# One parameter load in front, fewer warming products, and two chunks moved behind the slots' table in an attention and two-layer expert kernel

## The chip, the cores and the metric

The kernel runs on one core of a Trainium2 chip. A core has five engines that run side by side and meet at semaphores: TensorE (PE; matrix products into PSUM banks), VectorE (DVE), ScalarE (ACT), GpSimd (POOL) and SyncE (SP, which here only issues loads and stores). Each of SyncE, ScalarE and GpSimd has a DMA queue of its own. The metric is device time in microseconds, 576.02 us (median of 3 runs, 574.98 to 576.98).

## The reference

Linear attention, then two expert layers with a router each, all in fp32. 4 batches, 8 heads, 576 tokens, head size 64; 2304 tokens of width 512 after the attention; 8 experts with a hidden width of 1024 in both layers.

```python
kv = einsum('bhsd,bhse->bhde', k, v)
out = einsum('bhsd,bhde->bhse', q, kv)
x = out / sqrt(mean(out * out, -1) + 1e-6) * g_norm          # x: 2304 x 512

# layer 1: skip gate, top-1 expert, residual
active = x @ w_skip > 0
e = argmax(x @ w_gate); p = softmax(x @ w_gate)[e]
x[active] += p * (relu(x @ w1[e]) @ w2[e])

# layer 2: top-1 expert with room for 576 tokens each, no residual
e = argmax(x @ w_gate2); p = softmax(x @ w_gate2)[e]
out = p * (relu(x @ w1b[e]) @ w2b[e]) if kept else 0
```

## The kernel before

**Attention.** k, v and q come in a layout made on the host: `kin[b]` and `vin[b]` for each of the 4 batches, `qin[u]` for each pair of batches. SyncE issues their loads one after another, first the halves of batch 0, then batch 1, q of batches 0 and 1, k and v of batches 2 and 3, q of batches 2 and 3, then the first expert's `w1`. For each batch TensorE forms k^T v of all heads (`keys_values`, 80 records, L1175). ScalarE and VectorE each copy one half of it into `kvx[b]` (`kv_low`, L627; `kv_high`, L811), TensorE turns it (`turn_kv`, L1186), ScalarE copies the turned form to `kvt` (L634), TensorE multiplies it with `gw` (`gate_columns`, L1194), and VectorE copies the product (L817). In this way the routers' logits come out of the same products as the attention's outputs. `gw` are the gate weights times the norm's gains; VectorE makes it in its first two instructions (L806), which wait for all six parameter loads: `gates` (three loads), `gcol` (two) and `g8` (one; its tile is shown as `g` in the profile). All six are issued by ScalarE on its queue at the start.

**Tiles.** 18 tiles of 128 tokens follow (`outputs(t)`, L1209: 16 records into two of six banks, three tiles in flight). ScalarE squares (L640), VectorE sums (L821), ScalarE takes roots (L645), VectorE scales the tile before (L831) and its logits (L834, after which the banks are free) and every third tile sums the logits over heads (L842). GpSimd multiplies by the gains `g8` (L523), SyncE stores to `x_dram`. Batches 2 and 3 go between tiles: keys-values behind tiles 2 and 5, turning behind 3 and 6, gating behind 4 and 7. Behind tiles 0, 1 and 8 to 16 stand three warming products (`keep_warm`, L1161: a product of two constant matrices into a bank nobody reads; each gives two records), and between batch 0 and batch 1 stand 24.

**Layers.** VectorE computes the routing (`route`): the place of each token within its expert, then one-hot matrices `hot` (three pieces, L917) and `spread` (L910), from which TensorE makes the slots' table (`table`, L1255). With it GpSimd gathers the tokens of each expert (L551). Each expert is a run: `features` turns the rows (L1267), `up` (L1286, L1288) and `down`. Products are split in high and low parts. Tokens of layer 2's expert 0 that layer 1 leaves alone are computed ahead of layer 2's routing, in an extra run `early`: its first 192 such tokens in two tiles. Its second product is cut in 8 chunks for each tile (`early_soon`, L1366, L1367, L1372), which stand among layer 2's routing products (`offsets`, `table`); the rest (`early_late`) follows after the first run of layer 2.

TensorE, like every engine, takes its instructions in the order of the program.

Of the kernel before, what the change touches and what calls it, by code (L numbers as in the profile page):

```python
# [8 lines left out]
ALU = mybir.AluOpType  # L9
# [3 lines left out]
P = 128  # L13
# [3 lines left out]
BLOCK = 192  # L17


def build(nc, shape, q, k, v, g_norm, w_skip, w_gate, w1, w2, w_gate2, w1b, w2b, out):  # L20


    NB, NH, SEQ, HD = shape
    D = NH * HD
    N = NB * SEQ
    E, _, F = w1.shape
    KC, FC = D // P, F // P
# [6 lines left out]
    GH = 2 * E + 1  # L34
# [167 lines left out]
    def const(name, shape, dt=F32, p=P):  # L202
        n = 4
        for x in shape:
            n *= x
        end[0] += up32(n)
        return at(name, end[0] - up32(n), [p, *shape], dt)
# [6 lines left out]
    idm = const("idm", [NT])  # L214
    first_key, beyond = const("first_key", [E]), const("beyond", [E * L2.nt])
    blocks = const("blocks", [max(L1.region, L2.region) // BLOCK])
    gates = const("gates", [KC, GH])
    gw = const("gw", [PAIRS, GC])
    gcol = const("gcol", [1])
    eps = const("eps", [1])  # L220
    g8 = const("g8", [HD])
    none = const("none", [1], I32)


# [32 lines left out]
    with ctx:  # L257
        psum = ctx.enter_context(nc.psum_tensor("bank", [P, 8 * 512], F32))
        bank = [psum[:, n * 512:(n + 1) * 512] for n in range(8)]
# [125 lines left out]
        @block.sync  # L385
        def _(sp):
            def load_kv(b, pairs, landed):
                for tile, t in ((kin[b], k), (vin[b], v)):
                    sp.dma_start(tile[:, pairs, :], t[b][:, pairs, :]).then_inc(landed, 16)

            def load_q(u):
                for n, tiles in enumerate((slice(0, FIRST), slice(FIRST, J))):
                    sp.dma_start(qin[u][:, tiles, :, :], q[u][:, tiles, :, :]).then_inc(q_in[u][n], 16)

            def weights(L, t, e, split):

                if e == 0:
                    return t[0].rearrange(f"(c p) {split} -> p c {split}", p=P)
                i = sp.value_load(L.order[0:1, e:e + 1], min_val=0, max_val=E - 1)
                return t[bass.ds(i, 1)].rearrange(f"a (c p) {split} -> p (a c) {split}", p=P)  # L400

            def load_w1(L, e):
                u = (L.first + e) % 2
                sp.dma_start(w1raw[u][:], weights(L, L.w1, e, "f")).then_inc(w1_in[u], 16)

            def load_w2(L, e):
                u = (L.first + e) % 2
                sp.dma_start(w2raw[u][:], weights(L, L.w2, e, "d")).then_inc(w2_in[u], 16)

            overflow = Overflow(sp, "sp")  # L410

            def overflow_weights(L, e, m, n):
                sp.wait_ge(ov_out, (n + 1) * (16 * OT))
                sp.dma_start(ov_w1[:], L.w1[bass.ds(e, 1)].rearrange("a (c p) f -> p (a c) f", p=P)).then_inc(ov_w, 16)
                sp.dma_start(ov_w2[:], L.w2[bass.ds(e, 1)].rearrange("a (c p) d -> p (a c) d", p=P)).then_inc(ov_w, 16)

            load_kv(0, slice(0, PAIRS // 2), kv_first)
            load_kv(0, slice(PAIRS // 2, PAIRS), kv_in[0])
            load_kv(1, slice(0, PAIRS), kv_in[1])
            load_q(0)  # L420
            for b in range(2, NB):
                load_kv(b, slice(0, PAIRS), kv_in[b])
            load_q(1)
            load_w1(L1, 0)
            sp.wait_ge(kv_done, NB)
            load_w2(L1, 0)

            def store_weights(n):
                sp.wait_ge(weighted, n)
                cols = 2 if n == 1 else 1  # L430
                for a in range(NT // J):
                    sp.dma_start(token_rows(x_dram)[:, a, :, WCOL:WCOL + cols], weight[:, a * J:(a + 1) * J, 0:cols],
                                 allow_slow_non_contiguous=True).then_inc(w_out, 16)

            def second_weights(L):
                sp.wait_ge(known, 1 if L is L1 else 2)
                first = runs1[0] if L is L1 else runs2[0]
                sp.wait_ge(first.rows_in, first.landed)
                load_w1(L, 1)
                load_w2(L, 1)  # L440

            for n in range(NCH):
                t = n * CHUNK
                sp.wait_ge(scaled, t + CHUNK)
                sp.dma_start(token_rows(x_dram)[:, t // J, t % J:t % J + CHUNK, :], xa[:, t:t + CHUNK, :])\
                    .then_inc(x_out, 16)
            sp.wait_ge(x_out, 16 * NCH)
            store_weights(1)
            second_weights(L1)

            def prefetch(L, e):

                g = L.first + e
                nxt, i = (L, e + 2) if e + 2 < E else (L2, e + 2 - E)
                w1_split(sp, g)
                load_w1(nxt, i)
                w2_split(sp, g, FC - 1)
                load_w2(nxt, i)

            for e in range(E - 1):  # L460
                prefetch(L1, e)
            w1_split(sp, E - 1)
            w2_split(sp, E - 1, FC - 1)
            most = overflow.ask(L1)
            for w in range(2):
                sp.wait_ge(y_out[w], 16 * (early.r0 // 2))
            overflow.run(L1, overflow_weights, most)
            for a in range(NT // J):
                sp.dma_start(lgd[:, a * J:(a + 1) * J, :], token_rows(x_dram)[:, a, :, D:WCOL]).then_inc(lgd_in, 16)
            store_weights(2)  # L470
            second_weights(L2)
            for e in range(E - 2):
                prefetch(L2, e)
            most = overflow.ask(L2)
            for w in range(2):
                sp.wait_ge(y_out[w], 16 * ((LAST + 1 - w) // 2))
            overflow.run(L2, overflow_weights, most)

        @block.gpsimd
        def _(pool):  # L480
# [35 lines left out]
                    out=x_dram, out_offset=bass.IndirectOffsetOnAxis(ap=none[:], axis=0),  # L516
                    in_=xa[:, NT - 1, :], in_offset=None, bounds_check=N - 1, oob_is_err=False).then_inc(ov_out, 16)

            pool.wait_ge(params, 16 * 6)
            for t in range(NT):  # L520
                pool.wait_ge(normed, t + 1)
                row = xa[:, t, 0:D].rearrange("p (h d) -> p h d", h=NH)
                G.tensor_tensor(row, row, g8[:].unsqueeze(1).to_broadcast([P, NH, HD]), ALU.mult).then_inc(scaled, 1)  # L523

            def split_w1(g):
                for c in range(KC // 2):
# [87 lines left out]
        @block.scalar  # L614
        def _(act):
            A = nc.scalar
            act.dma_start(gates[:, :, 0:E], w_gate.rearrange("(c p) e -> p c e", p=P)).then_inc(params, 16)
            act.dma_start(gates[:, :, E], w_skip.rearrange("(c p) -> p c", p=P),
                          allow_slow_non_contiguous=True).then_inc(params, 16)
            act.dma_start(gates[:, :, E + 1:GH], w_gate2.rearrange("(c p) e -> p c e", p=P)).then_inc(params, 16)  # L620
            for a in range(2):
                act.dma_start(gcol[a * HD:(a + 1) * HD, :], g_norm.rearrange("(d a) -> d a", a=1)).then_inc(params, 16)
            act.dma_start(g8[:], g_norm.rearrange("(a d) -> a d", a=1).to_broadcast([P, HD])).then_inc(params, 16)

            def kv_low(b):
                act.wait_ge(kv_done, b + 1)
# [155 lines left out]
        def _(dve):  # L782
# [16 lines left out]
            steps = Steps()  # L799


            dve.wait_ge(params, 16 * 6)
            dve.wait_ge(consts, 3)
            for a in range(2):
                half = slice(a * HD, (a + 1) * HD)
                V.tensor_scalar(gw[half, :, a * GH:(a + 1) * GH], gates[half, :, :], gcol[half, 0:1], None,  # L806
                                ALU.mult).then_inc(gw_sb, 1)

            def kv_high(b):
# [346 lines left out]
        def _(pe):  # L1156
            T = nc.tensor

            def keep_warm(ps, products):
                for _ in range(products):  # L1160
                    T.matmul(ps[:, 0:P], ident[:], ones[:], start=True, stop=True)  # L1161
# [55 lines left out]
            keys_values(0, high_pairs)  # L1217
            turn_kv(0)
            gate_columns(0)
            keep_warm(bank[5], 24)  # L1220
            keys_values(1, range(PAIRS))
            turn_kv(1)
            gate_columns(1)
            for t in range(NT):
                outputs(t)
                for b in range(2, NB):
                    if t == MADE[b - 2]:
                        keys_values(b, range(PAIRS))
                    if t == TURNED[b - 2]:
                        turn_kv(b)  # L1230
                    if t == GATED[b - 2]:
                        gate_columns(b)
                if t not in (*MADE, *TURNED, *GATED) and t + 1 < NT:
                    keep_warm(bank[4], 3)
            keep_warm(bank[4], 30)

            def offsets(L):
# [212 lines left out]
            overflow.run(L1, overflow_products, overflow.ask(L1))  # L1450
            early_soon(0, range(0, 2))
            offsets(L2)
            early_soon(0, range(2, FC))
            table(L2)
            early_soon(1, range(FC))
            keep_warm(HID[1], 12)
            for half in range(2):
# [11 lines left out]
            overflow.run(L2, overflow_products, overflow.ask(L2))  # L1469


_INS = ["q", "k", "v", "g_norm", "moe_w_skip", "moe_w_gate", "moe_w1", "moe_w2", "moe2_w_gate", "moe2_w1", "moe2_w2"]


# [25 lines left out]
```

## Time and profile before

| | |
|---|---|
| median of 3 runs | 576.02 us (574.98 to 576.98) |
| profiled execution | 573.11 us |
| its span, first to last instruction | 571.4 us |
| TensorE busy (products) | 535.0 us, 94% |
| VectorE busy | 335.0 us, 59% |
| ScalarE busy | 268.4 us, 47% |
| GpSimd busy | 165.2 us, 29% |
| mean granted TensorE clock | 0.954 of full |

The profile is of one execution. Busy time does not tell what an engine waited for; this is read from the chain of work that ended last (followed back from the last instruction) and from the idle time before an instruction, which is printed with what ended it. The warming products count as busy, though nothing uses them. The granted clock is 1.00 at the full rate and 0.50 at half of it.

### The profile page before, as it was taken

The page shows a single profiled execution, that of the slowest core. Times are in us where ns is not written, and L with a number is a line of the kernel's source. Part 1 is how long each engine was busy: PE and PEld are TensorE (multiplying, and loading weights), DVE is VectorE, ACT ScalarE, POOL GpSimd, SP SyncE. Part 2 cuts the span into 40 slices and gives each one's busy share as a digit, 9 for nine tenths or more (in the row PEclk, how much of TensorE's full clock was granted, in tenths as well). Part 3 has the DMA queues.
Part 4 walks back from the last instruction along what each step waited for, and adds up shares of the span by engine and source line. Part 5 has one row for each costly group of instructions (what it writes and reads, how often), then busy time and mean ns, then how long its engine had stood idle before and what let it go on. Part 6 is the DMA issues. An engine that isn't in the chain of part 4 may idle for free.

```text
span 571.4 us, 9689 instructions
## 1 busy us (share of the span) xinstructions
PE 535.0 (94%) x3686; PEld 480.3 (84%) x3687; DVE 335.0 (59%) x760; ACT 268.4 (47%) x597; POOL 165.2 (29%) x165
## 2 busy tenths in 40 slices
PE   6199999999999999999989999999999999999993
PEld 6188888899999999999877979899897979898882
DVE  0003889878688788788685565535362645546430
ACT  1002445186576577577530364535352555545420
POOL 6001463413624633643503023040221303031101
PEclk9678999899999999999978799999999999999997
DMA  8990453399558576761022976463636355511000
GB/s 305 417 417 8 141 237 116 92 387 340 177 221 292 181 254 243 249 234 51 20 27 53 376 286 205 166 230 136 211 80 248 101 175 200 170 40 42 13 20 16
DMA packets 42515, 102.47 MB, mean 179 GB/s; under 512 B 11579, under 2 KB 11579, under 8 KB 41440
## 3 DMA queue, kind: packets, MB, share of 16 engines
q1 hardware_dynamic: 34976, 86.24, 42.3%
q0 software_dynamic: 5600, 15.48, 8.3%
q8 instruction: 33, 0.54, 0.4%
q10 hardware_dynamic: 1888, 0.07, 0.2%
q14 instruction: 18, 0.15, 0.1%
HBM read 89.77 MB, written 13.59 MB: 181 GB/s over the span
## 4 chain that ended last, share of the span: by engine, by line
PE 83%; DMA 6%; DVE 5%; issue 2%; ACT 1%; POOL 1%; ACTq 1%; POOLq 0%; DVEq 0%
PE bank L1286 10%; PE bank L1304 7%; PE bank L1352 6%; PE bank L1354 6%; PE bank L1353 6%; PE bank L1290 6%; PE bank L1291 6%; PE bank L1292 6%; PE bank L1267 5%; PE bank L1288 4%; DMA g<-in_g_norm 4%; PE bank L1209 3%; PE bank L1321 3%; PE bank L1306 3%; PE bank L1161 3%; DMA rows<-x_dram,rows_of 3%
## 5 line engine op out<-in xcount | busy, mean ns | idle before, releaser
L1045 DVE TENSOR_TENSOR w2l<-w2raw,w2h 128x512 fp32r<-128x512 f32 x128 | 88.3, 690 | 31.1 <-ACT w2h L677 29.5
L1286 PE MATMUL bank<-xt,w1h 128*128 128x384 f32 (+5 forms) x320 | 91.7, 365 | 0.0
L1288 PE MATMUL bank<-xt,w1l 128*128 128x192 f32 (+5 forms) x320 | 79.6, 249 | 0.0
L677 ACT CAST w2h<-w2raw 128x512 fp32r<-128x512 f32 x128 | 78.2, 613 | 0.0
L559 POOL DMA_INDIRECT out_rows<-yrow,rows_of x23 | 24.5, 1066 | 178.2 <-ACT yrow L740 178.2
L1290 PE MATMUL bank<-xt,w1h 128*128 128x384 f32 (+6 forms) x224 | 69.3, 309 | 1.3 <-issue 1.3
L1304 PE MATMUL bank<-hx,w2h 128*128 128x384 f32 (+5 forms) x256 | 69.3, 353 | 0.1
L1291 PE MATMUL bank<-xt,w1h 128*128 128x384 f32 (+6 forms) x224 | 69.2, 309 | 0.0
L1292 PE MATMUL bank<-xt,w1l 128*128 128x384 f32 (+6 forms) x224 | 69.1, 308 | 0.0
L663 ACT CAST w1h<-w1raw 128x1024 fp32r<-128x1024 f32 x64 | 64.8, 1053 | 0.0
L1288 PEld LDWEIGHTS bank<-xt,w1l 128*128 128x128 f32 x320 | 63.6, 199 | 0.0
L528 POOL TENSOR_TENSOR w1l<-w1raw,w1h 128x1024 fp32r<-128x1024 f32 x16 | 38.9, 2452 | 83.9 <-ACT w1h L663 83.9
L1286 PEld LDWEIGHTS bank<-xt,w1h 128*128 128x128 f32 x320 | 62.7, 196 | 0.2
L1029 DVE TENSOR_TENSOR w1l<-w1raw,w1h 128x1024 fp32r<-128x1024 f32 x48 | 58.1, 1240 | 7.4 <-ACT w1h L663 7.4
L1306 PE MATMUL bank<-hx,w2l 128*128 128x192 f32 (+5 forms) x256 | 61.5, 240 | 0.0
L1352 PE MATMUL bank<-w2h,hx 128*128 128x512 f32 (+2 forms) x144 | 58.1, 403 | 0.0
L551 POOL DMA_INDIRECT rows<-x_dram,rows_of x39 | 44.9, 1150 | 44.2 <-DVE rows_of L935 33.0
L1354 PE MATMUL bank<-w2h,hx 128*128 128x512 f32 (+2 forms) x144 | 56.8, 394 | 0.0
L1353 PE MATMUL bank<-w2l,hx 128*128 128x512 f32 (+2 forms) x144 | 56.8, 394 | 0.0
L1306 PEld LDWEIGHTS bank<-hx,w2l 128*128 128x128 f32 x256 | 48.9, 191 | 0.0
L1161 PE MATMUL bank<-ones,ident 128*128 128x128 f32 x306 | 45.2, 311 | 3.7 <-POOL ident L486 3.7
L1304 PEld LDWEIGHTS bank<-hx,w2h 128*128 128x128 f32 x256 | 48.1, 188 | 0.4 <-DVE yt L1071 0.3
(174 smaller groups left out, 934.0 us busy)
## 6 DMA issues: line engine op xcount, KB each, us to landing
w1raw<-in_moe_w SPq DMA_DIRECT2D x16, 2048.0 KB, 9.3
w2raw<-in_moe_w SPq DMA_DIRECT2D x16, 2048.0 KB, 9.9
x_dram<-xa SPq DMA_DIRECT2D x6, 792.0 KB, 4.0
kin<-in_k SPq DMA_DIRECT2D x3, 1152.0 KB, 19.5
vin<-in_v SPq DMA_DIRECT2D x3, 1152.0 KB, 21.7
qin<-in_q SPq DMA_DIRECT2D x2, 1536.0 KB, 24.1
qin<-in_q SPq DMA_DIRECT2D x2, 768.0 KB, 20.9
kin<-in_k SPq DMA_DIRECT2D x2, 576.0 KB, 5.6
```

Source lines behind the costliest of these rows:

```text
L677: A.copy(w2h[:, f, :], w2raw[g % 2][:, f, :]).then_inc(w2_hi, 1)
L1045: V.tensor_tensor(w2l[:, f, :], w2raw[g % 2][:, f, :], w2h[:, f, :].bitcast(F32), ALU.subtract)\
L1286: T.matmul(hidden[:, 0:2 * n].rearrange("p (s n) -> p s n", s=2), w1h[:, c, cols], xt[:, :, c, 0:n], start=(c == 0), stop=False)
L1288: last = T.matmul(ps, w1l[:, c, cols], xth[:, c, 0:n], start=False, stop=(c == KC - 1))
L1290: T.matmul(ps, w1h[:, c, cols], xth[:, c, 0:n], start=(c == 0), stop=False)
L1291: T.matmul(ps, w1h[:, c, cols], xtl[:, c, 0:n], start=False, stop=False)
L1292: last = T.matmul(ps, w1l[:, c, cols], xth[:, c, 0:n], start=False, stop=(c == KC - 1))
L1304: T.matmul(Y[d % 2][:, 0:2 * n].rearrange("p (s n) -> p s n", s=2), w2h[:, f, cols], ht[:, :, f, 0:n], start=(f == 0), stop=False)
L1306: last = T.matmul(Y[d % 2][:, 0:n], w2l[:, f, cols], hth[:, f, 0:n], start=False, stop=(f == FC - 1))
L1352: T.matmul(Y[r % 2][0:n, :], high, w2h[:, f, :], start=(f == 0), stop=False)
L1353: T.matmul(Y[r % 2][0:n, :], high, w2l[:, f, :], start=False, stop=False)
L1354: last = T.matmul(Y[r % 2][0:n, :], low, w2h[:, f, :], start=False, stop=(f == FC - 1))
```

## The change

Three edits. (1) On the host the gate weights, the skip weights, the gains as a column and the gains as a row are put into one array `by_row` of 128 rows with 133 numbers. One load brings it to the tile `given`, of which `gates`, `gcol` and `g8` are now parts; SyncE issues it ahead of all its other loads, and the six loads on ScalarE's queue are gone. (2) The 24 warming products between batches 0 and 1 are taken out, and those behind a tile are 1 instead of 3. (3) Chunks 6 and 7 of the early run's first tile come after the slots' table of layer 2, not before.

```diff
-    gates = const("gates", [KC, GH])
+    given = const("given", [KC * GH + 1 + HD])
+    gates = given[:, 0:KC * GH].rearrange("p (c g) -> p c g", c=KC)
+    gcol, g8 = given[:, KC * GH:KC * GH + 1], given[:, KC * GH + 1:KC * GH + 1 + HD]
...
+            sp.dma_start(given[:], by_row[:, :]).then_inc(params, 16)
             load_kv(0, slice(0, PAIRS // 2), kv_first)
...
-            pool.wait_ge(params, 16 * 6)
+            pool.wait_ge(params, 16)
...
-            act.dma_start(gates[:, :, 0:E], w_gate.rearrange("(c p) e -> p c e", p=P)).then_inc(params, 16)
-            act.dma_start(gates[:, :, E], w_skip.rearrange("(c p) -> p c", p=P),
-                          allow_slow_non_contiguous=True).then_inc(params, 16)
-            act.dma_start(gates[:, :, E + 1:GH], w_gate2.rearrange("(c p) e -> p c e", p=P)).then_inc(params, 16)
-            for a in range(2):
-                act.dma_start(gcol[a * HD:(a + 1) * HD, :], g_norm.rearrange("(d a) -> d a", a=1)).then_inc(params, 16)
-            act.dma_start(g8[:], g_norm.rearrange("(a d) -> a d", a=1).to_broadcast([P, HD])).then_inc(params, 16)
...
-            dve.wait_ge(params, 16 * 6)
+            dve.wait_ge(params, 16)
...
             gate_columns(0)
-            keep_warm(bank[5], 24)
             keys_values(1, range(PAIRS))
...
                 if t not in (*MADE, *TURNED, *GATED) and t + 1 < NT:
-                    keep_warm(bank[4], 3)
+                    keep_warm(bank[4], 1)
...
-            early_soon(0, range(2, FC))
+            early_soon(0, range(2, FC - 2))
             table(L2)
+            early_soon(0, range(FC - 2, FC))
             early_soon(1, range(FC))
...
+    gates = np.concatenate([inputs["moe_w_gate"], inputs["moe_w_skip"][:, None], inputs["moe2_w_gate"]], axis=1)
+    gains = inputs["g_norm"]
+    by_pair["by_row"] = np.concatenate([gates.reshape(-1, P, gates.shape[1]).transpose(1, 0, 2).reshape(P, -1),
+                                        np.tile(gains, P // d)[:, None], np.tile(gains, (P, 1))], axis=1)
```

The start of TensorE's program in the kernel before, from the first warming to the first tile (bank is any PSUM bank, `vin` and `kin` the batch's v and k, `kvx` the keys-values):

```order
L1161 MATMUL bank<-ones,ident 128x128 x20
L1175 MATMUL bank<-vin_79,kin_75 64x64 x40
L1186 MATMUL bank<-ident,kvx_83 128x128 x4
L1194 MATMUL bank<-gw,kvt 128x34 x4
L1161 MATMUL bank<-ones,ident 128x128 x24
L1175 MATMUL bank<-vin_80,kin_76 64x64 x40
L1186 MATMUL bank<-ident,kvx_84 128x128 x4
L1194 MATMUL bank<-gw,kvt 128x34 x4
```

The same piece in the changed kernel:

```order
L1156 MATMUL bank<-ones,ident 128x128 x20
L1170 MATMUL bank<-vin_79,kin_75 64x64 x40
L1181 MATMUL bank<-ident,kvx_83 128x128 x4
L1189 MATMUL bank<-gw,kvt 128x34 x4
L1170 MATMUL bank<-vin_80,kin_76 64x64 x40
L1181 MATMUL bank<-ident,kvx_84 128x128 x4
L1189 MATMUL bank<-gw,kvt 128x34 x4
```

The 24 warming products between the gating of batch 0 and the keys-values of batch 1 are gone; nothing else moved there.

TensorE's program around the slots' table of layer 2 in the kernel before (L1366 and L1367 are the high and low half of a chunk of the first tile, L1250 and L1255 the table, L1328 and L1372 the second tile):

```order
L1366 MATMUL bank<-w2h,hx 128x512
L1367 MATMUL bank<-w2h,hx 128x512
L1366 MATMUL bank<-w2h,hx 128x512
L1367 MATMUL bank<-w2h,hx 128x512
L1250 MATMUL bank<-beyond,ones 128x24
L1255 MATMUL bank<-spread,hot 128x24 x18
L1328 MATMUL bank<-w2h,hx 128x512
```

And in the changed kernel:

```order
L1244 MATMUL bank<-beyond,ones 128x24
L1249 MATMUL bank<-spread,hot 128x24 x18
L1360 MATMUL bank<-w2h,hx 128x512
L1361 MATMUL bank<-w2h,hx 128x512
L1360 MATMUL bank<-w2h,hx 128x512
L1361 MATMUL bank<-w2h,hx 128x512
L1322 MATMUL bank<-w2h,hx 128x512
```

Four products of 512 columns moved from before the table to behind it.

## Rows read from the trace of the kernel before

**Rows 1.** The page, the chain that ended last: shares of the span by line.
```profile
PE bank L1286 10%; PE bank L1304 7%; PE bank L1352 6%; PE bank L1354 6%; PE bank L1353 6%; PE bank L1290 6%; PE bank L1291 6%; PE bank L1292 6%; PE bank L1267 5%; PE bank L1288 4%; DMA g<-in_g_norm 4%; PE bank L1209 3%; PE bank L1321 3%; PE bank L1306 3%; PE bank L1161 3%; DMA rows<-x_dram,rows_of 3%
```

**Rows 2.** The same chain in order of time: start us, us, what.
```profile
4.01 20.30 DMA g<-in_g_norm
25.40 1.13 PE bank L1186 x4
...
29.11 8.09 PE bank L1161 x48
37.20 3.53 PE bank L1175 x80
...
44.04 1.75 PE bank L1209 x16
45.79 1.58 PE bank L1161 x6
...
49.05 0.87 PE bank L1161 x6
...
51.17 3.36 PE bank L1175 x80
```

**Rows 3.** Timeline, ScalarE and VectorE: start, us, instruction, [idle before <-releaser].
```profile
13.68 0.37 ACT L627 COPY kvx<-bank 64x256 f32<-64x256 f32 x1 [6.37 <-PE bank L1175]
24.34 0.54 DVE L806 TENSOR_SCALAR gw<-gates,gcol 64x68 f32<-64x68 f32 x2 [24.23 <-DMA g<-in_g_norm]
```

**Rows 4.** Timeline, SyncE's queue: issue of v of batches 1 and 2.
```profile
4.16 0.80 SPq L389 DMA_DIRECT2D vin<-in_v  x1
...
6.76 0.46 SPq L389 DMA_DIRECT2D vin<-in_v  x1
```

**Rows 5.** DMA issues (first k, v 1, v 2, last q): KB, us to landing.
```profile
kin<-in_k SPq DMA_DIRECT2D x1, 576.0 KB, 4.1
...
vin<-in_v SPq DMA_DIRECT2D x1, 1152.0 KB, 13.3
...
vin<-in_v SPq DMA_DIRECT2D x1, 1152.0 KB, 21.7
...
qin<-in_q SPq DMA_DIRECT2D x1, 1536.0 KB, 30.7
```

**Rows 6.** By stretch: PE, PEld, DVE, ACT, POOL busy (x), PEclk, DMA share, GB/s.
```profile
41.00:44.00 3.00, 1.74 (x12) 1.39 (x12) 0.48 (x2) 0.71 (x2) 0.00 (x0) 1.00 0.67 264
45.00:48.00 3.00, 3.00 (x18) 2.23 (x17) 0.69 (x1) 0.90 (x2) 0.00 (x0) 0.50 0.00 0
...
92.50:95.50 3.00, 2.50 (x23) 2.30 (x21) 2.75 (x9) 1.95 (x3) 0.38 (x1) 1.00 0.63 262
96.00:99.00 3.00, 3.00 (x28) 3.00 (x28) 2.73 (x10) 1.77 (x2) 0.00 (x0) 1.00 0.17 3
110.00:113.00 3.00, 2.50 (x13) 1.72 (x13) 1.83 (x7) 1.61 (x5) 2.13 (x3) 1.00 0.67 148
113.50:116.00 2.50, 2.50 (x11) 2.50 (x11) 1.46 (x3) 0.84 (x2) 0.00 (x0) 0.50 0.99 386
```

**Rows 7.** Timeline, the tile stage: outputs (PE) and sums of squares (DVE).
```profile
76.18 1.32 PE L1209 MATMUL bank<-kvx,qin 128*64 128x162 f32 x16
...
78.17 0.69 DVE L821 TENSOR_REDUCE ms<-sq 128x8 f32<-128x512 f32 x1 [0.42 <-ACT sq L640]
...
82.53 1.32 PE L1209 MATMUL bank<-kvx,qin 128*64 128x162 f32 x16
```

**Rows 8.** Chain in order of time, around the slots' table of layer 2.
```profile
303.53 0.43 PE bank L1366
...
304.50 2.01 PE bank L1255 x18
```

**Rows 9.** Timeline, VectorE and TensorE around the same table.
```profile
299.92 2.69 DVE L917 TENSOR_TENSOR hot<-lo,lane 128x768 fp32r<-128x768 f32 x3
...
312.63 0.99 PE L1267 MATMUL bank<-ident,rows 128*128 128x128 f32 x4 [0.78 <-DMA rows<-x_dram,rows_of]
```

More of the change, by code:

```diff
@@ L17, with build @@
 BLOCK = 192
-def build(nc, shape, q, k, v, g_norm, w_skip, w_gate, w1, w2, w_gate2, w1b, w2b, out):
+def build(nc, shape, q, k, v, by_row, w1, w2, w1b, w2b, out):
     NB, NH, SEQ, HD = shape
@@ L216, in build @@
     blocks = const("blocks", [max(L1.region, L2.region) // BLOCK])
-    gates = const("gates", [KC, GH])
+    given = const("given", [KC * GH + 1 + HD])
+    gates = given[:, 0:KC * GH].rearrange("p (c g) -> p c g", c=KC)
+    gcol, g8 = given[:, KC * GH:KC * GH + 1], given[:, KC * GH + 1:KC * GH + 1 + HD]
     gw = const("gw", [PAIRS, GC])
-    gcol = const("gcol", [1])
     eps = const("eps", [1])
-    g8 = const("g8", [HD])
     none = const("none", [1], I32)
@@ L522, in _ @@
                 row = xa[:, t, 0:D].rearrange("p (h d) -> p h d", h=NH)
-                G.tensor_tensor(row, row, g8[:].unsqueeze(1).to_broadcast([P, NH, HD]), ALU.mult).then_inc(scaled, 1)
+                G.tensor_tensor(row, row, g8.unsqueeze(1).to_broadcast([P, NH, HD]), ALU.mult).then_inc(scaled, 1)
             def split_w1(g):
@@ L805, in _ @@
                 half = slice(a * HD, (a + 1) * HD)
-                V.tensor_scalar(gw[half, :, a * GH:(a + 1) * GH], gates[half, :, :], gcol[half, 0:1], None,
+                V.tensor_scalar(gw[half, :, a * GH:(a + 1) * GH], gates[half, :, :], gcol[half, :], None,
                                 ALU.mult).then_inc(gw_sb, 1)
@@ L1469, in _ @@
             overflow.run(L2, overflow_products, overflow.ask(L2))
-_INS = ["q", "k", "v", "g_norm", "moe_w_skip", "moe_w_gate", "moe_w1", "moe_w2", "moe2_w_gate", "moe2_w1", "moe2_w2"]
+_INS = ["q", "k", "v", "by_row", "moe_w1", "moe_w2", "moe2_w1", "moe2_w2"]
 def kernel(**inputs):
```

## The prediction

> **How the profile was read.** First the shares of the chain that ended last, by line [rows 1]: nearly all are products of TensorE, as in a kernel bound by products, but one load alone stands among them with 4%, that of the gains g. So the chain was read next in order of time, from the start [rows 2]. The reader is to see there that from 4.01 us on nothing but this load stands on it, for 20.30 us, and that behind it come the turned keys-values of batch 0, 48 records of warming (8.09 us), the keys-values of batch 1, and only at 44.04 us the first tile's outputs. The timeline says the same from the other side [rows 3]: ScalarE had batch 0's result to copy at 13.68, while VectorE, which copies the other half, sat 24.23 us at its first instruction, which waits for g. Then the loads, with issue [rows 4] and time to landing [rows 5]: v of batch 1 landed at 4.16 + 13.3 = 17.5 us, v of batch 2 at 6.76 + 21.7 = 28.5. The data were not what TensorE waited for; six small parameter loads on ScalarE's queue were.
>
> **Part 1, the parameters in one array, ahead of k and v on SyncE's queue.** Six loads go, one of 128 rows of 133 numbers comes. The trace has no such load. From below it costs one issue, 0.5 us (0.46 for v of batch 2 [rows 4]); from above it takes as long as the first k load, nine times its size, at 4.1 us [rows 5], so it lands by about 5 us. VectorE needs it at 13.7, so anything under 12 us costs nothing but the 0.5 us by which all of SyncE's loads move back. Batch 0's keys-values start at 10 us behind 20 warming products, and its k and v are in some us before, which hides that delay.
> What is late next? Turning and gating batch 0 move from 25.4 to about 14.2 and end near 17 to 18 (25.40 to 29.11 is 3.7 us, in part at the lower clock [rows 2]). Then the products of batch 1 wait for its v: 17.5 + 0.5 = 18.0. From their start to the first outputs it is 44.04 - 37.20 = 6.84 us [rows 2]. First outputs at 24.8 instead of 44.04: 19.2 us. The 24 warming products (8.09) are inside this number, they are no second gain.
>
> **The clock in that stretch.** From 41 to 44 us TensorE had 1.74 of 3.00 busy, mostly in short products, at a granted clock of 1.00; in 45 to 48 it was 0.50, the lower of the two levels (1.2 of 2.4 GHz) [rows 6]. The changed kernel has just such a sparse stretch between 13.7 and 18, and the 24 warming products, dense and right ahead of batch 1's, are gone. I expect batch 1's products to begin at the lower clock. Such products were never run there: they take between 3.53 (as now) and twice that, 7.1. They are themselves dense, so I expect the clock back within them, and take 1.3 us for this with the steps behind; 0 and 5 are the ends (3.5 for the products, 1.5 for the steps). Left: 17.9.
> The Trainium skill (TensorE: Matmul & The Clock Gate, "What's actually happening") has the lower rate as the default, which activity releases. That speaks against taking warming away, and the trace agrees: 0.50 behind 1.74 of 3.00. With the clock kept the sum is 1.3 us better, with it lost to the end of the stage 3.7 us worse.
>
> **Part 2, 3 warming products to 1 behind each of 11 tiles.** In the first two tiles everything waits for TensorE: 1.58 and 0.87 us of warming stand on the chain [rows 2], two thirds of it go, 1.6 us. Tiles 2 to 7 have none. Keys-values of batch 2 then start at 51.17 - 17.9 - 1.6 = 31.7, after their landing at 28.5 + 0.5 = 29.0, so the load does not take the gain back; but at most 51.17 - 29.0 = 22.2 us can be won up to here, whatever the clock does. The last of q, issued before 11, needed 30.7 us [rows 5]: there by 42, and used from tile 9 on, some 18 us behind batch 2's products.
> From tile 8 on VectorE sets the pace. I price the saved warming there at nothing, though it is two thirds of 0.87, 0.58 us a tile. The reason [rows 7]: the outputs that began at 76.18 took 1.32, the squares follow for some 0.6, and VectorE, which had freed the bank just before 76.18, still stood 0.42 us until 78.17. The next such pair begins at 82.53. This path (bank freed, outputs, squares, sums, bank freed) and one logit sum give three tiles in 82.53 - 76.18 = 6.35 us, and no warming is in it. The most that the other reading can give is 9 x 0.58 = 5.2 us.
> What it may cost: TensorE was busy all through this stage. It falls to 3 x (1.32 + 0.29) = 4.8 of 6.35, or 76%. One stretch with 2.50 of 3.00 busy kept the clock (92.5 to 95.5, then 96 to 99), another with 2.50 of 3.00 lost it (110 to 113, then 113.5 to 116) [rows 6]; the one kept had long products back to back, as the tiles have. I take no loss, with 3 us as the other end: at the lower clock a tile's products are 2.6 us (twice 1.32) and the warming 0.5, 3.1 against 2.1, some three times for a few us each, since TensorE is then busy throughout and gets the clock back.
>
> **Part 3, chunks 6 and 7 of the early run's first tile behind the slots' table.** Four products of 0.43 us, at the clock of 0.50, stand between chunk 5 and the table, which starts at 304.50 [rows 8]. VectorE's last piece of `hot`, which the table needs, is done at 299.92 + 2.69 = 302.6, and the rows gathered through the table are what the features wait for at 312.63, with TensorE idle for 0.78 [rows 9]. The table can start 1.7 us sooner and the gathers with it. But the four products (0.9 to 1.7, by the clock) then stand between table and features, with the second tile and 12 warming products as before. So what can be won is that idle of 0.78 and what the four products save by a higher clock, less what the table loses by running partly at the lower one. I take 0.9 us; the ends are -1 (the clock rises later, since the table's products are short) and 1.7, and 3 more if the clock, with less idle, stays up afterwards.
>
> **Sum.** 17.9 + 1.6 + 0 + 0.9 = 20.4 us. The profiled execution took 573.1 (span 571.4, 1.7 around it): 552.7. It was 2.9 us faster than the median of the three timed runs, 576.0; against that the forecast is 555.6 us. What lies behind the tile stage (routing, gathers, the sixteen runs of experts) only moves along.
>
> **Rivals.**
> - *Clock kept or regained early.* Nothing lost in batch 1, and the stretch of 45 to 48 at 0.50 is not repeated (1.7 us more), up to the bound of 22.2: with part 3 some 23 us, and 25 if the clock stays up behind the early run: 551 to 553. For it: the clock falls with a delay, as 41 to 44 at 1.00 shows. Against: the sparse stretch is longer than that one.
> - *The tile stage loses the clock.* 3 us as above and 1.5 more on batch 1 and the first tiles: gain 15.9, time 560. For it: 76% busy, less than a stretch that lost it.
> - *Each removed product is paid.* 5.2 us more: 550.4. Against: rows 7.
> - *The load is late anyway.* If it takes 20.3 us like g, it lands at 21.2, 3.1 earlier; with the 8.1 and 1.6 of warming and part 3 the gain is 13.7 and the time 562. Against: g had five loads ahead of it and k and v beside it, the new one has nothing in front. The Trainium skill (DMA: Bandwidth & Descriptors, "Queues, rings and completion order") says that each DMA engine takes turns between queues and takes each in order; g's 20.3 us beside 4.1 for the first k agree with the first half.
> - *Slower.* The clock stays at 0.50 from batch 1 to the last tile. Price: 3 x 3.5 for keys-values, 18 x 1.3 for outputs, about 5 for turning and gating, 39 us, less the cover by VectorE (9 x 0.8, some 7): 32 against the 20.4 won, 588. It decides once the loss passes 20, two thirds of the stage. Against: the same six records of warming took 1.58 at 45.79 and 0.87 at 49.05 [rows 2], so the clock came back as soon as TensorE was the bound, and it is the bound here in tiles 0 to 7.
>
> **Numbers.** The forecast, whose own spread is 553 to 558.5: 0.58. Clock kept: 0.18. Tile stage loses the clock: 0.14. Each product paid: 0.04. Late load: 0.03. Slower: 0.02; the last 0.01 is for no difference. The range takes in the first three with their ends: 550 to 562. Under 0.3% (1.7 us) a change could not be told from none. Faster 0.97, same 0.01, slower 0.02.
>
> **What would show it.** The new load lands by 5 us; VectorE's products of the gains end before 13.7; batch 1's keys-values start at about 18, with the landing of v as what ended the wait; first outputs near 26; keys-values of batch 2 between 29 and 32 us; three tiles still take 6.35 us and VectorE still waits about 0.4 us for the squares; in the second layer the features follow the warming without idle. It is wrong if three tiles take under 6.2 us, if the clock is 0.50 for more than a few us between 30 and 70, or if something other than v of batch 1 holds up its products.

## The result and the profile after

The changed kernel took 544.85 us (median of 4, 543.89 to 551.43) against 575.75 for the kernel before (574.98 to 576.98): ratio 0.948, 95% interval 0.942 to 0.955. The forecast was 555.6 us, in a range of 550 to 562. The direction was right and the gain, 30.9 us, one and a half times the 20.4 that was forecast; the time lies outside the range. A second set on another chip (e6 below) gave 549.15 us (546.34 to 551.2), ratio 0.958 (0.947 to 0.969), a gain of 25.6 us. Over both sets and the runs listed with them, nine executions of the changed kernel lie between 543.9 and 551.4 us, and those of the kernel before between 566.7 and 580.9. So much of the answer lies in why one kernel has so many times. The profiles of e3 and e5 below are of executions over 1.5% above the fastest of their kernel; that of e5, at 575.66 us, stands at the median of the kernel before.

The profiled executions of the two kernels are 573.11 and 551.43 us, 21.7 apart, which is close to the 20.4 of the prediction's sum. The profiled execution of the changed kernel was its longest. The rest of the gain lies between the profiled executions and the medians: 2.6 us on the side of before (2.9 in the forecast, which carried it over to the changed kernel), and 6.6 on the side of after, which it did not see.

The chain that ended last, in order of time, of the kernel after (start us, us, what), answers to [rows 2]:

```profile
3.74 6.24 PE bank L1156 x40
9.97 3.53 PE bank L1170 x80
...
14.08 0.67 PE bank L1181 x4
...
15.41 1.08 PE bank L1189 x8
16.49 5.35 PE bank L1170 x80
...
22.35 1.13 PE bank L1181 x4
...
26.45 2.43 PE bank L1204 x16
28.88 0.73 PE bank L1156 x2
29.61 1.86 PE bank L1204 x16
...
33.14 3.36 PE bank L1170 x80
```

The load of the gains is gone from the chain, and nothing is idle for long. First outputs stand at 26.45 instead of 44.04, 17.6 us sooner (forecast 17.9), keys-values of batch 2 at 33.14 instead of 51.17, 18.0 us sooner (forecast 19.5). Batch 1's keys-values start at 16.49, right behind the gating of batch 0, and take 5.35 instead of 3.53 us. Issue of v of batch 1 (timeline, SyncE's queue) and the landings of the new load and of this v (DMA issues: KB, us to landing):

```profile
4.02 0.47 SPq L390 DMA_DIRECT2D vin<-in_v  x1
```

```profile
given<-in_by_row SPq DMA_DIRECT2D x1, 66.5 KB, 2.0
...
vin<-in_v SPq DMA_DIRECT2D x1, 1152.0 KB, 11.6
```

The new load landed in 2.0 us. And v of batch 1 landed at 4.02 + 11.6 = 15.6 us, not at the 18.0 that the prediction had from 17.5 [rows 4, 5] plus an issue. In the four profiles with the six loads on ScalarE's queue this v landed at 15.9, 16.3, 17.2 and 17.5 us; in the nine with the one load, at 15.1 to 15.7 in eight and at 16.9 in one (e11). So the 17.5 was the latest landing of all, and how much of the difference comes from taking the six loads away is not shown. Nothing was late next: the keys-values started behind the gating and waited for no data, which the prediction had named as a sign that it is wrong.

The same kernel by stretch (PE, PEld, DVE, ACT, POOL busy (x), PEclk, DMA share, GB/s), answers to [rows 6]:

```profile
13.70:17.00 3.30, 2.24 (x28) 1.94 (x28) 0.63 (x2) 0.78 (x2) 0.00 (x0) 1.00 1.06 424
17.50:30.50 13.00, 11.40 (x98) 9.13 (x100) 1.41 (x3) 1.77 (x4) 0.00 (x0) 0.50 1.00 423
31.00:34.00 3.00, 3.00 (x52) 2.52 (x50) 1.82 (x5) 1.50 (x3) 0.17 (x1) 1.00 1.06 447
...
92.50:99.00 6.50, 6.24 (x21) 4.83 (x22) 3.18 (x10) 2.63 (x7) 2.16 (x3) 0.50 0.83 267
```

Behind the sparse stretch at 14 to 17 the clock is at 0.50 for 13 us, as forecast, and it is there again at the first run of layer 1, for twice as long as before the change. Neither length is a property of the kernel, as the experiments show.

The tile stage of after (timeline), answers to [rows 7]:

```profile
51.76 1.32 PE L1204 MATMUL bank<-kvx,qin 128*64 128x162 f32 x16 [0.76 <-DVE glt L829]
...
53.75 0.69 DVE L816 TENSOR_REDUCE ms<-sq 128x8 f32<-128x512 f32 x1 [0.50 <-ACT sq L635]
...
58.13 1.33 PE L1204 MATMUL bank<-kvx,qin 128*64 128x162 f32 x16 [0.86 <-DVE glt L829]
...
64.43 1.32 PE L1204 MATMUL bank<-kvx,qin 128*64 128x162 f32 x16 [0.77 <-DVE glt L829]
```

Three tiles take 6.37 and 6.30 us, against 6.35 before. TensorE now stands idle ahead of the outputs where it made warming products, and VectorE still waits 0.50 us for the squares. Nothing is won there, and the clock stayed up, with TensorE busy for 19.5 of the 23 us from 47 to 70, more than the 76% of the prediction.

### The profile page after: what moved, and what is told of

It reads as the page before. It is cut to its first block, busy times and chain, and to the rows that moved or that the text cites. A ratio compares the mean times of both kernels' runs of the same rounds, so it can differ in the third digit from the quotient of the medians.

```text
span 549.7 us, 9500 instructions
## 1 busy us (share of the span) xinstructions
PE 520.4 (95%) x3594; PEld 465.0 (85%) x3595; DVE 335.5 (61%) x760; ACT 268.0 (49%) x597; POOL 161.4 (29%) x165
## 4 chain that ended last, share of the span: by engine, by line
PE 85%; DVE 6%; issue 2%; DMA 2%; ACT 1%; POOL 1%; POOLq 0%; DVEq 0%
PE bank L1280 10%; PE bank L1298 7%; PE bank L1346 6%; PE bank L1348 6%; PE bank L1347 6%; PE bank L1284 6%; PE bank L1285 6%; PE bank L1286 6%; PE bank L1261 5%; PE bank L1282 4%; PE bank L1315 3%; PE bank L1300 3%; PE bank L1170 3%; PE bank L1204 3%; PE bank L1156 3%
## 5 line engine op out<-in xcount | busy, mean ns | idle before, releaser
L1040 DVE TENSOR_TENSOR w2l<-w2raw,w2h 128x512 fp32r<-128x512 f32 x128 | 88.3, 690 | 31.0 <-ACT w2h L672 29.5
L1280 PE MATMUL bank<-xt,w1h 128*128 128x384 f32 (+5 forms) x320 | 89.0, 358 | 0.0
L1282 PE MATMUL bank<-xt,w1l 128*128 128x192 f32 (+5 forms) x320 | 78.4, 245 | 0.0
L1282 PEld LDWEIGHTS bank<-xt,w1l 128*128 128x128 f32 x320 | 62.1, 194 | 0.0
L1280 PEld LDWEIGHTS bank<-xt,w1h 128*128 128x128 f32 x320 | 61.1, 191 | 0.2
L553 POOL DMA_INDIRECT rows<-x_dram,rows_of x39 | 44.3, 1135 | 42.2 <-DVE rows_of L930 30.9
L1034 DVE SCALAR_TENSOR_TENSOR hx<-bank,hx 128x256 fp32r<-128x256 f32 (+3 forms) x88 | 29.5, 366 | 28.9 <-ACT hx L677 28.7
## 6 DMA issues: line engine op xcount, KB each, us to landing
kin<-in_k SPq DMA_DIRECT2D x3, 1152.0 KB, 19.2
```

Source lines behind the costliest of these rows:

```text
L1040: V.tensor_tensor(w2l[:, f, :], w2raw[g % 2][:, f, :], w2h[:, f, :].bitcast(F32), ALU.subtract)\
L1280: T.matmul(hidden[:, 0:2 * n].rearrange("p (s n) -> p s n", s=2), w1h[:, c, cols], xt[:, :, c, 0:n], start=(c == 0), stop=False)
L1282: last = T.matmul(ps, w1l[:, c, cols], xth[:, c, 0:n], start=False, stop=(c == KC - 1))
```

## The experiments

Times are medians of 4 executions (10 for e3 and e5, 5 for e11), beside the kernel before on the same chip: 576.5 us beside e1 to e4, 574.8 beside e5 to e8, 574.4 beside e9 to e12. A ratio with its interval is against those. The single profiles are compared by their stages, since the medians of one kernel move by several us from set to set.

**e1: part 1 alone.** The changed kernel with

```diff
             gate_columns(0)
+            keep_warm(bank[5], 24)
             keys_values(1, range(PAIRS))
...
-                    keep_warm(bank[4], 1)
+                    keep_warm(bank[4], 3)
...
-            early_soon(0, range(2, FC - 2))
+            early_soon(0, range(2, FC))
             table(L2)
-            early_soon(0, range(FC - 2, FC))
```

> Part 1 alone: one parameter load in front, all warming products and the order around the slots' table as before. By the steps of the prediction: the 24 warming products (4 to 5 us at the full rate, 8 at half) end before or just after v of batch 1 lands at 18, so batch 1's keys-values start at 18 to 21 at the full rate and the first outputs at 25 to 28: 16 to 19 us off the kernel before, some 557 to 560 us. Theory A (the extra 10 us of the changed kernel's timed runs come from the clock behind layer 1, through part 3): this kernel shows nothing of them, 557 or more. Rival B (they come with the early start itself, by the place of the sparse stretches): this kernel shows them, below 552.

554.28 us, ratio 0.965 (0.960 to 0.970). First outputs in its profile at 29.5, a little later than expected, since the 24 warming products ran until 22.60 at the full rate. The load alone gives 22 us at the median. That is below 557 and above 552: it fits neither theory's number.

**e2: part 1 and the 24 products out.** As e1, without the first of its three edits.

> Part 1 and the 24 warming products taken out; 3 products behind a tile and the order around the slots' table as before. Batch 1's keys-values start behind the gating at 16.5 and take 5.4 us at the lower clock, as in the profile of the changed kernel, first outputs near 26.5. Against part 1 alone the two roads to the first outputs differ by less than 2 us. Theory A: 557 to 560. Rival B: below 552.

550.04 us (546.09 to 553.23), ratio 0.957 (0.950 to 0.964). That is Rival B's number, below 552. Against e1 it is 4.2 us less, where under 2 us was expected. Its profile is of an execution of 547.39 us. The chain in order of time, of e2:

```profile
16.11 1.08 PE bank L1189 x8
17.19 3.53 PE bank L1170 x80
...
22.55 1.09 PE bank L1189 x8
...
24.03 1.33 PE bank L1204 x16
25.35 0.86 PE bank L1156 x6
26.22 1.26 PE bank L1204 x16
```

and the same kernel by stretch:

```profile
13.70:17.20 3.50, 2.23 (x26) 1.74 (x24) 0.43 (x1) 0.95 (x2) 0.00 (x0) 1.00 1.02 415
17.20:24.00 6.80, 5.23 (x92) 4.27 (x92) 1.03 (x3) 0.95 (x2) 0.00 (x0) 1.00 1.01 430
```

Up to its first outputs this kernel is the changed one, instruction for instruction on TensorE. The sparse stretch is nearly as busy (2.23 of 3.50, beside 2.24 of 3.30), and here the clock did not fall: keys-values of batch 1 take 3.53 us, and the first outputs stand at 24.03, where the profile of after has 26.45. e8 below, which has the changed kernel's program until far behind the tiles, kept the clock too. Its chain in order of time:

```profile
17.12 3.53 PE bank L1170 x80
...
23.96 1.33 PE bank L1204 x16
...
28.64 3.35 PE bank L1170 x80
```

From the start of batch 1's keys-values it has 6.84 us to the first outputs and 11.5 to the keys-values of batch 2; after has 9.96 and 16.65. So the lower clock cost 3.1 us up to the outputs and 5.1 up to batch 2. The 24 products were worth nothing here (e1 has its outputs 5.5 us later than e2), and with the same program the clock is kept in one execution and lost in another. The prediction's first rival was no other mechanism, it was the same one in another execution.

Six profiles have this start of the program: the clock fell in after, e6, e7 and e10, and was kept in e2 and e8. The length of the 20 warming products at the very start goes with it: they took 6.2 to 6.5 us in the three that lost the clock at 17 to 18 us (after, e7, e10), 6.9 in the two that kept it, and 7.6 in e6, which lost it at 23.5. That the one decides the other is not shown.

The Trainium skill (TensorE: Matmul & The Clock Gate, "What's actually happening") says that the point at which the clock rises varies between runs of one kernel, by some 0.5 us. Here the first warming products vary by 1.5 us, and behind them a whole stretch of 13 us at 0.50 stands in one profile and not in the other.

**e3: part 3 alone.** The kernel before with the last edit of the change.

> Part 3 alone: chunks 6 and 7 of the early run's first tile behind the slots' table, all else as before. The prediction had 0.9 us for it, 575. Theory A: some 8 to 10 us, 566 to 568, and a mean granted clock higher by 0.015 to 0.02, with the second layer's start (routing, table, first run) no longer at 0.50 for 17 us. Rival B: about 575, within 2 us, the clock the same.

574.01 us (567.83 to 577.96), ratio 0.993 (0.988 to 0.997). Theory A falls: part 3 does not carry the missing 10 us. Rival B's number, about 575, holds.

**e4: part 2 alone.** The kernel before without the 24 products and with 1 instead of 3 behind a tile.

> Part 2 alone: no 24 warming products and 1 instead of 3 behind a tile, with the six parameter loads and the order around the slots' table as before. By the profile batch 1's keys-values start at 29 instead of 37 and take 5.4 instead of 3.6 at the lower clock, the steps behind 1.3 more: first outputs 4.5 to 5 us sooner, and 1.6 us in the first two tiles: 569 to 570. If each removed product behind a tile were paid, 564.

572.07 us (563.42 to 573.1): three of its four executions took 571.7 to 573.1, the fourth 563.4, and no ratio is given. The expectation of 569 to 570 is missed by 2 to 3 us. The start of its profile is later than was expected. The chain in order of time, of e4:

```profile
3.88 28.07 DMA g<-in_g_norm
33.03 1.13 PE bank L1186 x4
...
36.74 5.87 PE bank L1175 x80
...
47.22 2.43 PE bank L1209 x16
```

Here g took 28.07 us, not the 20.30 of [rows 2], and so it did in e3 (27.65). The profile on which the prediction stood had an early landing. Here TensorE was at 0.50 until 51.4 us, so the keys-values of batch 1 ran wholly at the lower clock.

**e5: the kernel before, again.**

> The kernel before, unchanged, for a second profile. In two kernels with the six parameter loads as before, g took 27.7 and 28.1 us to land, against 20.3 in the profile that the prediction used. Theory (that profile was an early landing): g lands 26 to 29 us behind its issue again and the first outputs start at 48 to 52 us, the execution takes 575 to 578. Rival (the landing is 20 us as a rule, and the two kernels had bad luck): about 20 and 44.

573.28 us (566.74 to 580.85), ratio 0.995 (0.989 to 1.001). Its chain in order of time:

```profile
3.86 28.23 DMA g<-in_g_norm
...
36.88 6.68 PE bank L1161 x48
43.56 3.53 PE bank L1175 x80
...
50.66 2.43 PE bank L1209 x16
```

The queue that carried the six loads, on e5's page (packets, MB, share of 16 engines), has many small packets:

```profile
q10 hardware_dynamic: 1888, 0.07, 0.2%
```

The theory holds: three profiles out of four with the six loads have g landing 27.7 to 28.2 us behind its issue. First outputs at 50.66 are 6.6 us later than in the first profile of the same kernel, yet its span is only 2.5 us longer. From the first chunk of the early run to its late products this execution took 30.1 us where the first profile took 33.6 (293.75 to 327.41), and the eight runs of layer 1 were 1.9 us shorter; both by the clock. The profile of before was early in one place and late in another, and its total hid both.

**e6: the changed kernel, again.**

> The changed kernel, unchanged, for a second profile of it. Theory (its usual execution keeps the clock at the start, the profiled one lost it from 17 to 31 us): execution 543.5 to 545, mean clock about 0.983, no stretch at 0.50 before 60 us, first outputs at 23.5 to 24.5 and the keys-values of batch 2 held up by the landing of its v at 27.5 to 28. Rival (the clock falls at the start in every execution and the 7 us come from the second layer's start): the start as in the first profile, first outputs at 26.5, and the difference behind 290 us.

549.15 us (546.34 to 551.2). The profiled execution took 550.49 and lost the clock later than the first (from 23.5 on), with first outputs at 25.4: between the theory and its rival. Its four executions order themselves by the mean granted clock: 0.969, 0.972, 0.976, 0.981 go with 551.20, 550.49, 547.81, 546.34 us. In the first set 0.966 went with 551.43 and 0.982 to 0.984 with 543.9 to 545.1. From 0.966 to 0.983 the time at the lower rate falls from 2 x 0.034 x 549.7 = 37 us to 18, and the execution by 6.6 us. The theory that the usual execution is one of 544 falls: the kernel has times all the way from 544 to 551. Four of the five executions of the first set lie at 544 to 545, and none of the four of this one below 546; whether that is the chip or chance, no run tells.

**e7: the one load on ScalarE's queue.**

```diff
-            sp.dma_start(given[:], by_row[:, :]).then_inc(params, 16)
...
             A = nc.scalar
+            act.dma_start(given[:], by_row[:, :]).then_inc(params, 16)
```

> The changed kernel with its one parameter load issued by ScalarE on its own queue, where the six stood, not by SyncE. What made g late was either the queue beside k and v or the many small pieces (1888 packets for 0.07 MB). If the pieces: the one load lands within 5 us of its issue here too, and the time is that of the changed kernel, within 2 us. If the queue: it lands 15 us or more behind its issue and 5 us or more of the gain go.

550.82 us (550.69 to 552.4), ratio 0.963 (0.953 to 0.973); the load landed in 2.6 us, and the first outputs stand at 25.0. The engine that issues makes no difference that shows, while the load is issued first.

**e8: the changed kernel without part 3.**

> The changed kernel without part 3: chunks 6 and 7 before the slots' table again. The prediction had 0.9 us for it. If that holds, 545 to 546, with TensorE idle for 0.6 to 0.8 us ahead of the features again. If part 3 mainly keeps the clock at the second layer's start, 548 or more.

550.6 us (545.57 to 554.07), ratio 0.964 (0.952 to 0.975), against 0.958 for e6 beside it: within the spread. The profiles can be compared more closely, since those of e8 and e6 lost the clock at the same place there, for 6.8 us from just behind the first chunk. The chain in order of time of e8:

```profile
279.87 2.01 PE bank L1249 x18
...
284.90 3.02 DMA rows<-x_dram,rows_of
...
287.96 0.55 PE bank L1261 x2
```

and of e6:

```profile
284.13 2.00 PE bank L1249 x18
...
289.69 2.68 PE bank L1156 x24
292.36 0.48 PE bank L1261 x2
```

The first chunk is at 270.5 in e8 and at 275.9 in e6. So the table ends 11.4 us behind it without part 3 and 10.2 with it, the features start at 17.5 and 16.5: part 3 gives 1.0 us, for which the prediction had 0.9. With it the features follow the last warming product (289.69 + 2.68), without it they wait for the gathered rows, both as forecast.

**e9: the six loads, in front.** The kernel before, with its six parameter loads issued by SyncE ahead of k and v (`act.dma_start` to `sp.dma_start`, moved up).

> The kernel before, with its six parameter loads issued by SyncE ahead of k and v instead of by ScalarE. It asks whether the one array is needed or only the place. If the place does it: the six land within 6 us, k and v some 3 us later than before, first outputs at 26 to 31 with the 24 warming products still there: 555 to 560. If the many small pieces are slow by themselves: they hold up k and v behind them by 10 us or more, 562 or more.

559.85 us (556.05 to 562.2), ratio 0.978 (0.970 to 0.985). All six landed 2.0 to 4.3 us behind their issue, but the last k and v of batch 0 came late (chain in order of time, of e9):

```profile
5.79 8.56 DMA vin<-in_v
14.40 1.85 PE bank L1175 x40
```

So the place does most of it, 14.6 us at the median against 22.2 of e1, which has the one array in the same place. In the profiles the first outputs are 3.6 us apart (33.14 against 29.54): batch 0's products end 2.1 us later here, behind the six issues and their packets, and the 24 warming products took 7.07 us against 5.44, by the clock.

**e10: the one load beside k and v.** As e7, but issued by ScalarE behind a wait that ends at about 4 us.

> The changed kernel with its one load issued by ScalarE at about 4 us, when the loads of k and v are under way (in e7 it was issued at 0.9, ahead of their data). g was issued at 3.9 and took 20 to 28 us. If standing beside k and v in a second queue is what makes a load late: 10 us or more, VectorE's products of the gains after 14 us and the first outputs later by as much. If it was the number of pieces in the five loads ahead of g: it lands within 5 us and the time is that of e7, 550 to 551.

550.62 us (547.6 to 551.64), ratio 0.958 (0.951 to 0.966). The DMA issues of e10:

```profile
given<-in_by_row ACTq DMA_DIRECT2D x1, 66.5 KB, 7.3
```

The landing fits neither branch of the expectation: 7.3 us, against 2.0 in front. It still landed in time, at 11.2 us, so the kernel's time did not move. Standing beside k and v cost this load 5 us; with the six loads in front (e9) the small pieces cost little too. So that g took 20 to 28 needs both: the small pieces ahead of it on its own queue, and k and v beside them. The Trainium skill (DMA: Bandwidth & Descriptors, "Queues, rings and completion order") has each DMA engine alternate between queues packet by packet and take one queue in order; the landings fit this: g, with nearly all of the 1888 packets ahead of it, took 20 to 28 us beside k and v, and the load of e10, the only one on its queue, 7.3. That a load pays one turn for each packet ahead of it is inferred, as no run counts the turns.

**e11: the waits at the start filled.**

```diff
             keys_values(0, high_pairs)
+            keep_warm(bank[5], 4)
             turn_kv(0)
+            keep_warm(bank[5], 5)
             gate_columns(0)
             keys_values(1, range(PAIRS))
+            keep_warm(bank[4], 4)
             turn_kv(1)
+            keep_warm(bank[4], 5)
             gate_columns(1)
+            keep_warm(bank[4], 3)
```

> The changed kernel with 3 to 5 warming products in each of the five waits between the keys-values of batches 0 and 1 and the first outputs (21 in all, some 2.3 us at the full rate, each in a wait of 0.4 to 0.7 us). Theory (the clock at the start is what separates its executions of 544 and of 551): no stretch at 0.50 before 60 us in the profile, first outputs at 24, and all executions within 543 to 547. Rival (the difference lies behind the tiles): still 544 to 551, or slower by up to 1 us.

547.96 us (547.58 to 554.02), ratio 0.955 (0.949 to 0.962). Its profile has no stretch at 0.50 before 75 us, with first outputs at 24.8, as the theory had it; but this execution took 554.02, and it lost the clock for 17 us at layer 2's routing (e11 by stretch):

```profile
17.00:24.00 7.00, 6.98 (x111) 6.44 (x112) 0.73 (x2) 0.95 (x2) 0.00 (x0) 1.00 1.00 421
274.00:290.00 16.00, 16.00 (x53) 13.04 (x52) 11.42 (x41) 0.32 (x1) 1.88 (x2) 0.50 0.11 8
```

The other four took 547.6 to 548.0, above the 543 to 547 of the theory. So the start is one of several places and not the one that separates the executions.

**e12: e11, and the wait ahead of layer 2's routing filled.**

```diff
             up(early)
+            keep_warm(HID[1], 18)
             overflow.run(L1, overflow_products, overflow.ask(L1))
```

> As e11, with 18 more warming products in TensorE's wait of 2.6 us between the early run's first product and its second, ahead of layer 2's routing. Theory: the clock no longer falls at the second layer's start; from the first chunk to the late products of the early run it is 25 to 26.5 us instead of 28 to 29, the execution 541 to 545. Rival: the routing and the table set that stretch, and it stays at 28.

546.57 us (544.23 to 547.68), ratio 0.952 (0.945 to 0.959), the mean clock 0.984 to 0.987 in all four. From the first chunk to the late products it is 27.4 us, against 28.8 and 28.0 in the two profiles of after and 27.9 in e2, which has no such filling: at most about 1 us, not the 1.5 to 4 expected, for the clock now fell a little later (282.5 to 285.9), behind the routing's short products. The four executions lie within 3.5 us, those of the changed kernel within 7.5 and 4.9 in its two sets; but e7, with nothing filled, has 1.7, so a narrower spread is not shown. Nor is it shown that the kernel is faster than the changed one (0.945 to 0.959 beside 0.942 to 0.955 and 0.947 to 0.969).

## Why the prediction was wrong

- **The step that failed: the start.** The first term of the sum is "First outputs at 24.8 instead of 44.04: 19.2 us", 17.9 after the clock. The 44.04 holds 20.30 us for g from one profile; three more with the six loads have 27.7 to 28.2, and the two of them that keep the 24 warming products have the first outputs at 50.66 (e5) and 50.38 (e3). So the term was 6.3 to 6.6 us too small for such an execution. From e5, which took what the kernel before takes at the median, to the two profiles of e8 and after the first outputs come 26.7 us sooner where the clock is kept and 24.2 where it is lost. The spans of e5 and e8 differ by 573.9 - 543.9 = 30.0 us, those of e5 and after by 24.2, beside gains of 30.9 and 25.6 us at the medians of the two sets.
- **The last step of the sum.** From profile to profile 20.4 us were forecast and 21.7 measured, but that agreement is luck. The profile of before was early at the start and late behind it, and 2.9 us were added to the forecast, as if both kernels stood by the same amount above their profiled executions. For after the difference has the other sign: 6.6 us in the first set (551.43 against 544.85), and still 2.3 against the median of e6, 549.15. One profile cannot tell this; the range of 550 to 562 had one price for each place and none for the spread over executions.
- **What is late next.** Forecast: v of batch 1 at 18.0, and the keys-values wait for it. Measured: landed at 15.6, and they started at 16.49 (17.1 and 17.2 in e8 and e2) without a wait for data. The mechanism was wrong here, by 0.8 to 1.5 us. In the profiled pair it is hidden: the start was 1.5 us earlier and the way to the first outputs 1.8 us longer than forecast, and so 17.6 stands beside 17.9 by luck.
- **The clock.** Priced at 1.3 us behind the start, with 0 and 5 as ends. Measured 3.1 up to the first outputs and 5.1 up to batch 2 in one execution (after against e8), 0 in others (e2, e8). The place and the sign were right where it fell. That it falls in some executions and not in others, here and at several more places, was not in the forecast.
- **Part 2.** 1.6 us forecast in the first two tiles. In the two profiles that kept the clock there, from the first tile's outputs to the third's it is 3.35 us (e8, one product) and 4.24 (e2, three), 0.9 less: three products took 0.86 us there, and not the 1.58 of the row behind the first tile, which ran at 0.50. Nothing was forecast from tile 8 on, and 6.35 stayed 6.30 to 6.37; up to the routing's first product the two profiles are 1.0 us apart. The clock stayed up from 31 to 75 us in every profile with one product and the one load. The small weight for "each removed product is paid" was right.
- **Part 3.** 0.9 forecast, 1.0 between two profiles (e8, e6); at the medians it is within the spread.
- **The 24 products** were inside the first term, as said. They cost 5.5 us where they were left in (e1 against e2), and the clock was kept in e2 without them.
- **The rivals.** "Clock kept" is what some of the executions do; its time, 551 to 553, was too high, as it rests on the same 44.04 and the same 2.9. "Late load" and "slower" did not come.

What stays open: why g landed at 20.3 once and at about 28 three times, how much of the difference between the sets is the chip, and what decides which stretches a given execution loses.

## What to carry to other kernels

Small parameter loads belong into one array and ahead of everything else that the first product waits for; which engine issues it matters little, what stands ahead of it on its queue and beside it matters much. When a wait of one profile is the largest term, look at it in a second profile before its length goes into a sum, and read the mean granted clock of each execution beside its time. Warming products in front of a dense pass took more time (5.4 us in e1) than the lower clock cost up to the same outputs (3.1 us). In waits that are there anyway they stood beside a mean clock of 0.984 to 0.987 in all four executions (e12), but no gain in time is shown.

## What the runs showed of the hardware

With the same instructions on TensorE and nearly the same busy time (2.23 of 3.50 us, 2.24 of 3.30), the granted clock stayed at 1.00 in one execution and was at 0.50 for the next 13 us in another. Keys-values of 80 records took 3.53 us at the higher clock and 5.87 wholly at the lower (e4): 1.66 times as long, not twice. In e11 TensorE was busy for 16.00 of 16.00 us (274 to 290, the early run's chunks and the routing's products) and the clock stayed at 0.50; the prediction had expected that batch 1's dense products would bring it back within themselves. A load of 66.5 KB landed in 2.0 us in front of k, v and q and in 7.3 us beside them, and one of 32 KB behind more than a thousand small packets in 20 to 28.
